# Row-tiled transposes and four-tile output steps in a fused attention and expert kernel, with a reordered opening

## The diff under test

- The turns of a and r, b and k, and u and v: 8 transposes of 128 rows become 16 of 64 rows, and the two halves go to different PSUM banks. The consumers read each half from its own bank.
- The turn of w: the w rows of two batches now lie on both partition halves, so 8 transposes of 64 rows become 4 of 128.
- `make_z`: each matmul with 64 output rows becomes two with 32.
- `make_y` and `turn_state`: r is stored plainly (`rT`) and no longer block by block with zeros (`rbd`); each head contracts over its own 40 rows, and heads of even and odd pairs go to different banks and crossed halves. `scale_y` and `copy_state` read the result in three parts instead of one, in turns with each other.
- The diagonal blocks for GpSimd are gathered ahead of the masks (`gather_low`, `gather_high`), and `blk` has three buffers.
- In the opening the order of work is changed on SyncE, TensorE, ScalarE and VectorE; in the loop `make_x1` stands ahead of `turn_w`.

```diff
         P, X, C = 128, self.PAIRS, self.C
-        self.w_raw = sb("w_raw", [P, X, 2, DP])
+        self.w_raw = sb("w_raw", [P, X // 2, 2, DP])
         self.ar_raw = sb("ar_raw", [P, X, 2, DP])
         self.bk_raw = sb("bk_raw", [P, X, 2, DP])
         self.uv = [sb(f"uv{h}", [P, X, 2, DP]) for h in range(2)]
         self.zv = [sb(f"zv{h}", [P, X, 2, D]) for h in range(2)]
         self.azk = [sb(f"azk{h}", [P, X, 2, C]) for h in range(2)]
-        self.rbd = [sb(f"rbd{x}", [P, X, 2, C]) for x in range(2)]
+        self.rT = [sb(f"rT{x}", [P, X, C]) for x in range(2)]
         self.sT = [sb(f"sT{h}", [P, X, D]) for h in range(2)]
         self.st = [sb(f"st{h}", [P, X, D]) for h in range(2)]
         self.zeros = sb("zeros", [P, 1])
...
-        D = self.w.shape[3]
-        out = self.w_raw[0:self.C].rearrange("t x q e -> t (x q) e")[:, :, 0:D]
-        return [(self.loaded_w, out, self.rows(self.w, n))]
+        D, C = self.w.shape[3], self.C
+        return [(self.loaded_w, self.w_raw[C * b:C * (b + 1)].rearrange("t x q e -> t (x q) e")[:, :, 0:D],
+                 self.tokens(self.w, n)[b].rearrange("h t e -> t h e")) for b in range(2)]
 
     def ar_loads(self, n):
         D, C = self.w.shape[3], self.C
...
-        def of_head(n, q, rows=slice(0, P)):
+        def of_half(n, q, rows=slice(0, P)):
 
             return (its_first, its_second)[q](n)[rows].rearrange("s (x t) -> s x t", x=X)
 
@@ -244,8 +249,30 @@
         def solved(n, q, at, odd):
             return by_head(its_first(n), solved_rows(q, at, odd))[:, odd::2, :]
 
-        def rbd_of(n):
-            return spare[n - 2] if 2 <= n < OPENING else rbd[n % 2]
+        def rT_of(n):
+            return spare[n - 2] if 2 <= n < OPENING else rT[n % 2]
+
+        def crosswise(n, x, q, lo, cols):
+
+
+            odd = x % 2
+            at = lo + x // 2 * cols
+            return (its_first, its_second)[odd](n)[half_rows(q ^ odd, D), at:at + cols]
+
+        def its_y(n, x, q):
+            return crosswise(n, x, q, 0, C)
+
+        def its_state(n, x, q):
+            return crosswise(n, x, q, X // 2 * C, D)
+
+        def uncrossed(n, lo, cols):
+
+            def part(bank, rows):
+                return bank[rows, lo:lo + X // 2 * cols].rearrange("e (x t) -> e x t", x=X // 2)
+
+            yield slice(0, E), part(its_first(n), slice(0, E))
+            for q in range(2):
+                yield half_rows(q, D), part(its_second(n), half_rows(1 - q, D))
 
         def half_rows(q, count=DP):
             return slice(DP * q, DP * q + count)
...
             return (2 * BLK - 1) * (n + 1 if n < 2 else 3 if n < OPENING else n)
+
+        def lane_slot(n):
+            return (2, 0, 1, 2)[n] if n < OPENING else n % 2
 
         def window_steps(n):
             return n + 1 < WINDOWS, n + 2 < WINDOWS
...
                 at = inverted(n) - (2 * BLK - 1)
-                halves = slice(n % 2, n % 2 + count)
-                x, mine = blk[:, halves], inv[:, halves]
+                at_lane = lane_slot(n)
+                x, mine = blk[:, at_lane:at_lane + count], inv[:, n % 2:n % 2 + count]
                 wait(pool, inverse_turned, n + count - 2)
                 nc.gpsimd.tensor_copy(mine, inv_unit[:].unsqueeze(1).broadcast_to([P, count, BLK, X])).then_inc(solve, 1)
                 pool.wait_ge(lanes_filled, n + count)
...
-                pe.wait_ge(loaded_w, 16 * (n + 1))
+                pe.wait_ge(loaded_w, 32 * (n + 1))
                 if n <= OPENING:
                     wait(pe, rows_copied, n - 1)
+                    if n == 1:
+                        pe.wait_ge(decayed, 1)
                 elif n == OPENING + 1:
                     pe.wait_ge(masked_ak, 2 * n)
                     pe.wait_ge(blocks_copied, 2 * n)
                 else:
                     pe.wait_ge(rows_copied, n)
-                for x in range(X):
-                    last = nc.tensor.transpose(its_second(n)[0:E, x * C:(x + 1) * C], pair(w_raw, x, slice(0, C)),
-                                               ident[0:C, 0:C])
+                for x in range(X // 2):
+                    last = nc.tensor.transpose(its_w(n)[0:E, x * P:(x + 1) * P], pair(w_raw, x), ident[:])
                 last.then_inc(turned_w, 1)
 
             def turn_ar(n):
                 pe.wait_ge(loaded_ar, 32 * (n + 1))
-                pe.wait_ge(decayed, n + 1)
+                if n:
+                    pe.wait_ge(decayed, n + 1)
                 if n <= OPENING:
                     wait(pe, x_copied, n - 1)
                 else:
@@ -717,15 +749,19 @@
                     if n == OPENING + 1:
                         pe.wait_ge(x_copied, n)
                 for x in range(X):
-                    last = nc.tensor.transpose(its_both(n)[0:E, x * P:(x + 1) * P], pair(ar_raw, x), ident[:])
+                    for z in range(2):
+                        last = nc.tensor.transpose(of_half(n, z, slice(0, E))[:, x], pair(ar_raw, x, half_rows(z)),
+                                                   ident[half_rows(z), half_rows(z)])
                 last.then_inc(turned_ar, 1)
 
             def turn_bk(n):
                 pe.wait_ge(loaded_bk, 64 * (n + 1))
                 pe.wait_ge(scaled_a, 2 * (n + 1))
-                pe.wait_ge(r_apart, 2 * (n + 1))
+                pe.wait_ge(r_apart, n + 1)
                 for x in range(X):
-                    last = nc.tensor.transpose(its_both(n)[0:E, x * P:(x + 1) * P], pair(bk_raw, x), ident[:])
+                    for z in range(2):
+                        last = nc.tensor.transpose(of_half(n, z, slice(0, E))[:, x], pair(bk_raw, x, half_rows(z)),
+                                                   ident[half_rows(z), half_rows(z)])
                 last.then_inc(turned_bk, 1)
 
             def cross(n):
@@ -734,7 +770,7 @@
                     for z in range(2):
                         for q in range(2):
                             rows = half_rows(q, D)
-                            last = nc.tensor.matmul(of_head(n, q, half_rows(z))[:, x], bkT[n % 2][rows, x, z, :],
+                            last = nc.tensor.matmul(of_half(n, q, half_rows(z))[:, x], bkT[n % 2][rows, x, z, :],
                                                     azk[n % 2][rows, x, q, :], start=True, stop=True)
                 last.then_inc(crossed, 1)
 
@@ -764,8 +800,11 @@
                 for x in range(X):
                     for q in range(2):
                         rows = slice(0, P if q == 0 else E)
-                        last = nc.tensor.matmul(its_z(n)[half_rows(q), x * D:(x + 1) * D], azk[half][rows, x, q, :],
-                                                zv[half][rows, x, q, :], start=True, stop=True)
+                        for at in range(2):
+                            mine = slice(BLK * at, BLK * (at + 1))
+                            last = nc.tensor.matmul(its_z(n)[half_rows(q)][mine, x * D:(x + 1) * D],
+                                                    azk[half][rows, x, q, mine], zv[half][rows, x, q, :],
+                                                    start=True, stop=True)
                 last.then_inc(z_made, 1)
 
             def solve_block(n, at, signal):
...
                 for x in range(X):
-                    last = nc.tensor.transpose(its_both(n)[0:E, x * P:(x + 1) * P], pair(uv[half], x), ident[:])
+                    for z in range(2):
+                        last = nc.tensor.transpose(of_half(n, z, slice(0, E))[:, x], pair(uv[half], x, half_rows(z)),
+                                                   ident[half_rows(z), half_rows(z)])
                 last.then_inc(turned_uv, 1)
 
             def add_state(n):
...
-                            last = nc.tensor.matmul(of_head(n, q, half_rows(z))[:, x], uvT[rows, x, half_rows(z)],
-                                                    rbd_of(n)[rows, x, q, :], start=True, stop=True)
+                            last = nc.tensor.matmul(of_half(n, q, half_rows(z))[:, x], uvT[rows, x, half_rows(z)],
+                                                    rT_of(n)[rows, x], start=True, stop=True)
                 last.then_inc(read_made, 1)
 
             def make_y(n):
@@ -847,12 +888,13 @@
                 wait(pe, st_copied, n - 1)
                 for x in range(X):
                     for q in range(2):
-                        nc.tensor.matmul(its_first(n)[half_rows(q, D), x * C:(x + 1) * C], st[half][0:E, x, :],
-                                         rbd_of(n)[0:E, x, q, :], start=x == 0, stop=False, skip_group_check=True)
+                        rows = half_rows(q, D)
+                        nc.tensor.matmul(its_y(n, x, q), st[half][rows, x, :], rT_of(n)[rows, x],
+                                         start=x < 2, stop=False, skip_group_check=True)
                 for x in range(X):
                     for q in range(2):
-                        last = nc.tensor.matmul(its_first(n)[half_rows(q, D), x * C:(x + 1) * C], bk_row[half][:, x, q, :],
```

(112 more changed lines are left out.)

192 lines of the change are left out of this document (102 added, 90 removed).

## What the kernel has to compute

```python
def _attn_ref(r, k, v, w, a, b):          # all (4, 8, 768, 40), float32
    state = np.zeros((B, H, D, D))
    for t in range(S):
        y[:, :, t] = np.einsum('bhd,bhde->bhe', rt, state)
        Sa = np.einsum('bhde,bhe->bhd', state, at)
        state_decay = state * wt[:, :, None, :] - np.einsum('bhd,bhe->bhde', Sa, bt)
        state = state_decay + np.einsum('bhd,bhe->bhde', vt, kt)
    return y

def _moe_ref(x, w1, w2, w3, w_out):       # d_model 320, d_ff 1024
    return ((x @ w1) * (x @ w2) @ w3) @ w_out

def _moe2_ref(x, w_in, w_out):            # d_ff 2048
    h = np.maximum(x @ w_in, 0.0)
    return h * h @ w_out
```

## The kernel as it stood

| what | value |
|---|---|
| time, median of 3 | 1025.86 us |
| the profiled execution | 1025.72 us, span 1024.0 us |
| PE / PEld busy over the span | 96% / 81% |
| DVE / ACT / POOL busy | 63% / 42% / 44% |
| PE busy in 0 to 150 us | 125.94 us |
| PE busy in 150 to 300 us (the first expert tile) | 141.23 us |
| PE busy in 300 to 900 us | 595.51 us |
| PE busy in 900 to 1024 us | 117.82 us |
| granted TensorE clock, 75 to 125 us | 0.89, then 0.86 of full speed |
| granted TensorE clock, 300 to 900 us | 1.00 |

### One profiled run, no edit

The page is one execution under the profiler, slowest core; times in us unless marked ns, Lnnn a source line. Parts: engine busy times, 40 slices in busy tenths (PEclk is TensorE's granted clock), DMA queues, the critical chain, the costliest instruction groups (busy, mean ns, idle before and its releaser), DMA issues.

```text
span 1024.0 us, 32228 instructions
## 1 busy us (share of the span) xinstructions
PE 980.6 (96%) x13312; PEld 825.2 (81%) x13312; DVE 640.9 (63%) x1053; ACT 427.3 (42%) x884; POOL 449.6 (44%) x1468
## 2 busy tenths in 40 slices
PE   5988889999899999999999999999999999999998
PEld 5776767778797888897888897888887878888797
DVE  6876566777865666666567666567567565342333
ACT  3443443455543344444344444344444344332332
POOL 4777734626527336347346346346356355100000
PEclk8999899999999999999999999999999999999999
DMA  9954566666886774766775757665757744555552
GB/s 179 183 139 92 143 160 200 182 160 212 241 224 182 177 156 130 199 150 175 160 170 131 190 152 187 156 158 141 190 146 200 155 121 127 177 189 180 157 164 77
DMA packets 267408, 169.34 MB, mean 165 GB/s; under 512 B 199680, under 2 KB 229376, under 8 KB 267264
## 3 DMA queue, kind: packets, MB, share of 16 engines
q1 hardware_dynamic: 267264, 167.29, 63.9%
HBM read 141.03 MB, written 26.21 MB: 163 GB/s over the span
## 4 chain that ended last, share of the span: by engine, by line
PE 76%; DVE 6%; issue 2%; ACT 2%; ACTq 0%; DVEq 0%
PE aside L876 31%; PE moe_bank L963 17%; PE moe_bank L948 8%; PE both L840 2%; PE both L850 2%; PE both L737 2%; PE both L854 2%; PE both L767 2%; PE both L775 1%; PE both L750 1%; PE both L818 1%; PE both L826 1%; PE both L863 1%; PE both L720 1%; PE both L704 1%
## 5 line engine op out<-in xcount | busy, mean ns | idle before, releaser
L677 POOL TENSOR_TENSOR inv_tmp<-blk,inv 128x60 f32<-128x60 f32 (+26 forms) x713 | 204.6, 287 | 367.4 <-DVE blk L1476 313.2
L680 POOL TENSOR_TENSOR inv<-inv,inv_tmp 128x60 f32<-128x60 f32 (+26 forms) x713 | 229.6, 322 | 55.8
L963 PE MATMUL moe_bank<-v_ring,h_hi 128*128 128x320 f32 x768 | 176.9, 318 | 0.0
L876 PE MATMUL aside<-xT_hi,w_ring 128*128 128x512 f32 x480 | 149.1, 408 | 3.5 <-DVE h_lo L1545 3.5
L876 PE MATMUL aside<-x2T_hi,w_ring 128*128 128x512 f32 x480 | 148.1, 406 | 4.2 <-DVE h_lo L1545 4.1
L1555 DVE SCALAR_TENSOR_TENSOR aside<-aside,left 128x512 f32<-128x512 f32 x96 | 66.7, 695 | 113.8 <-ACT left L1263 113.8
L963 PEld LDWEIGHTS moe_bank<-v_ring,h_hi 128*128 128x128 f32 x768 | 128.8, 189 | 5.4
L1545 DVE TENSOR_TENSOR h_lo<-aside,h_hi 128x512 fp32r<-128x512 f32 x144 | 97.5, 677 | 51.3 <-ACT h_hi L1255 50.5
L1255 ACT CAST h_hi<-aside 128x512 fp32r<-128x512 f32 x144 | 84.6, 587 | 94.4 <-DVE aside L1555 49.1
L963 PE MATMUL moe_bank<-v_ring,h_lo 128*128 128x320 f32 x384 | 119.1, 310 | 0.0
L1263 ACT ACTIVATE left<-aside 128x512 f32<-128x512 f32 x96 | 57.4, 598 | 112.6 <-PE aside L876 112.3
(11 more groups left out here) (147 smaller groups left out, 1466.6 us busy)
## 6 DMA issues: line engine op xcount, KB each, us to landing
w_ring<-gate_rows SPq DMA_DIRECT2D x40, 640.0 KB, 4.6
w_ring<-win_rows SPq DMA_DIRECT2D x40, 640.0 KB, 4.1
v_ring<-wout_rows SPq DMA_DIRECT2D x80, 320.0 KB, 3.1
v_ring<-fold_rows SPq DMA_DIRECT2D x48, 320.0 KB, 4.0
gate_rows<-w_ring SPq DMA_DIRECT2D x8, 640.0 KB, 6.3
win_rows<-w_ring SPq DMA_DIRECT2D x8, 640.0 KB, 4.8
wout_rows<-v_ring SPq DMA_DIRECT2D x16, 320.0 KB, 5.6
stage<-in_moe_w SPq DMA_DIRECT2D x8, 512.0 KB
```

The costliest lines, as they stand in the source:

```text
L677: nc.gpsimd.tensor_tensor(tmp, x[:, :, j, 0:j].unsqueeze(3).broadcast_to(shape), mine[:, :, j:j + 1, lo:X].broadcast_to(shape), ALU.mult). ...
L680: nc.gpsimd.tensor_tensor(mine[:, :, 0:j, lo:X], mine[:, :, 0:j, lo:X], tmp, ALU.add).then_inc(solve, 1)
L876: last = nc.tensor.matmul(bank(use), w, x, start=n == 0, stop=n == len(terms) - 1)
L963: last = nc.tensor.matmul(bank(f"o{s}")[:, 0:M], h[at % RING][:, s * P:(s + 1) * P], weights[:, rest * M:(rest + 1) * M], start=f == 0 and ...
```

## Timing with the edit

The edit saved 1.3% of the run time.

The changed kernel takes 1013.18 us (median of 6 runs, 1009.77 to 1017.88) beside 1026.03 us before: a ratio of 0.9873, 95% interval 0.9847 to 0.9900. The forecast was 996 us with a range of 981 to 1010 us. The way was right, the size was not: 13 us came and 30 were counted on.

What follows compares the result with a forecast made beforehand. TensorE was taken to bound the kernel; 0.14 + 0.65 + 0.47 + 0.19 = 1.45 us a window, 29 us for 20 windows, counted as 25, plus 5 us: 1025.9 - 30 = 996 us, range 981 to 1010 us.

Steps and rivals of the forecast that it cites:

- The step on the three big turns: Turns by 64-row transposes: overlap on different row halves takes each from 0.87 to 0.6-0.7 us, about 0.65 us a window together.
- Output and state together: First half of the output from 1.02 to about 0.55 us, state's turn from 0.61 to 0.42 us: 0.47 + 0.19 a window.
- The turn of w: TensorE's turn of w as 4 transposes of 128 rows: from 0.58 to about 0.44 us, 0.14 us a window.
- The z step: Twice the records on TensorE, 64 at 0.013 to 0.017 us: 0.85 to 1.1 for 0.93 us, no gain.
- The step on the opening: GpSimd's 31.2 us of waits for lanes, shortened by earlier lanes, the third buffer and shorter TensorE steps: 5 us less.
- The step from 150 to 300 us: TensorE idles 9 us behind VectorE and ScalarE there; part of the saving becomes waiting, so 25 us counted instead of 29.
- The other side named in the prediction: 64-row transposes do not overlap, 16 take 1.16 us for 0.87; net 0.5 us a window more, 1036 us; chance slower 0.08.

Runs made afterwards that it cites:

- Stores first: Changed kernel with SyncE's stores of y 2 and 3, then both x loads, ahead of two folded-row loads and staged load 11: 1009.26 us, ratio 0.9825.
- a third edit: Changed kernel with the two heads of odd pairs taken in the other order in the second half of the output step: alone 1012.06 us, ratio 0.9877.

## Looking back

### Why the prediction was wrong

The kernel became 13 us faster (1013.2 for 1026.0 us, ratio 0.9873) because TensorE sets the time of its interleaved loop and its steps became shorter: in the late loop a window takes 451.9/12 us instead of 465.9/12, 1.17 us less. The largest part is the output and the turn of the state on four tiles: with these two over all rows again, in a kernel that keeps the number of instructions but adds both heads of a pair, so that its output is not the reference's, the late loop took 0.46 us a window more and the kernel 1021.8 us, beside 1027.4 before the change on the same chip. It was not the 30 us of the forecast for three reasons.

**The step on the three big turns (0.87 to 0.6-0.7 us each, 0.65 us a window together) failed.** The durations themselves were right, or better: 0.59 us. With the turns of b, k and of u, v at 128 rows again the kernel took 1010.7 us, no slower, and the two turns proved worth 0.09 us a window in the late loop, near the limit of what it resolves. What was missed lies at the two ends of the step, where TensorE changes between matmuls over all rows and matmuls on tiles. By the starts of the single records, the 64-row transposes go through at twice the rate: a pair every 0.055 us for one 128-row transpose every 0.109, which takes 0.32 us off the turn of b and k. But the last expert matmul is followed by the turn after 0.24 us instead of 0.15, and the first weight load of the next expert piece starts 0.15 us behind the last transpose and no longer together with it. In the chain of waits this shows as an expert piece of 1.95 or 2.01 us for 1.76 or 1.85. It is the kind of tile ahead and not the length of the step: when the 64-row transposes were put in an order with hardly any overlap, the turn was as long as the old one (0.86 us) and the piece behind it still 2.02 us. The Trainium skill, TensorEngine Tiling (Array Packing), Key Properties, says that a change of tiling mode drains TensorE; the 0.09 to 0.12 us that each change costs in the starts here agree with it. Of the 0.20 us a window that the chain leaves for the two turns, about half went into waits of TensorE for VectorE, which rose from 0.2 to 2.4 us over 12 windows.

The same happened inside the output step. Its first half went from 1.02 to 0.59 us as predicted from the cross products' rate, but the second, which I left at 0.90, went to 1.02; it was 0.90 again only when the first half ran over all rows, and not when its own order was changed. The gap between the halves was 0.15 us with four tiles ahead and 0.05 without. Output and state together are worth 0.46 us, where 0.66 were counted.

The turn of w did not fall to 0.44 us: it moves the same 512 columns and took 0.58 us in both forms. Undone alone it changed the late loop by 0.03 us a window, which is within what the late loop varies by. The z step, from which I expected nothing, fell from 0.93 to 0.73 us and is worth 0.17 us a window.

**The step on the opening (5 us less) had the wrong sign, +4.0 us.** I read that GpSimd waited 31.2 us for lanes, 14.6 of it at the start, and took the rest as savings. The start was 13.4 us; the 14.6 us were a wait at the end of the opening, after 130 us, and only about 3 us lay between the inversions. GpSimd did begin 2.7 us earlier, and lost 2.3 us of it because VectorE turned the second inverse behind a state that was not ready; moving that one call let the loop start 2.4 us earlier and gave 1010.4 us. At the end SyncE issued the store of the last y 7.5 us after it was scaled, behind loads of weights and the first load of x. The folding of w3, which had filled TensorE there, was already done, so TensorE stood for 8.01 us waiting for x (5.8 in a second profile). Stores first alone gave 1009.3 us. Both, with a third edit of no effect on the step it aimed at, gave 1004.2 us and a loop that starts at 140.5 us instead of 148.2. With the opening in its old order and the new steps the kernel took 1011.2 us and the loop started at 145.8 us, still 1.6 us later than before the change: the old order would not have brought the 5 us either. Why the new steps cost the opening these 1.6 us is open; each start is from one profile, and two profiles of the changed kernel differ by 0.8 us.

**The step from 150 to 300 us (4 us taken off for waits behind VectorE and ScalarE) was too small.** From the first `turn_rows` of the loop to the last 13 windows the gain was 1.3 us, where 1.17 us a window would have given 7. TensorE's busy time did fall there by 6.6 us, and 5.3 us came back as idle time. 3.9 us of that are stalls in the middle of the read step and of the turn of the state, with no wait of the program, and 1.0 us is a longer wait of the turn of u and v for ScalarE, which was itself held up by a DMA of weights. The largest stall, 2.06 us at 328.7 us, stands at the same record in all nine profiled executions with this number of TensorE instructions, and in none of the six with another number. With two of the turns, the z step or the turn of w put back, this stretch took 238.4, 239.2 and 239.7 us instead of 243.1. The run that puts back the turn of w has more TensorE instructions and no stall, so it is where they fall and not how many they are. That TensorE waited there for its next block of instructions is likely, since nothing of the program waits, but it is not shown.

The chain of one late window adds up. The three turns give 0.84 us, the output and the state 0.47 and the z step 0.20; the pieces behind the three turns take back 0.51. The forecast had no term for the other thing that changed: `make_x1` now stands ahead of the turn of w, so the expert piece that stood behind the four-tile solve step stands behind 128-row transposes and takes 1.76 us instead of 1.96, of which 0.09 are lost again in the next solve step. That makes 1.11 of the 1.14 us between the two chains. The parts undone one by one (0.46, 0.09, 0.17, 0.03 and 0.19 us for a and r, the last with waits of VectorE in it) add to 0.94 of 1.17 us a window. By the chain 0.11 of the missing 0.23 us is the new place of `make_x1`, which no run undid; the rest is not settled, and each edit also moved the waits, so the parts need not add up.

The other side named in the prediction, that 64-row transposes do not overlap, did not come: 16 of them take 0.59 us alternating and 0.86 us one half after the other.

### What to carry to other kernels

Price a step on sub-tiles together with its two ends: a change between tiles and the full array cost about 0.1 us each way here. A turn that saved 0.32 us by the rate of its transposes kept 0.12 of it, while the output and the state, longer and next to each other, kept 0.47 of 0.59. The order of steps has a price too: an expert piece behind 128-row transposes took 0.2 us less than behind a four-tile step. When an opening is reordered, follow one chain to its last consumer: filler taken from the end and a store issued behind loads that could wait cost more than the earlier start of GpSimd gave. When a wait is counted as a saving, find out when it happens; a total and a longest wait do not say it.

### What the runs showed of the hardware

- 64-row transposes of this kind start every 0.055 us on one row half. Alternating between the row halves they start in pairs 0.004 us apart, a pair every 0.055 us, so the two row tiles run side by side at the full factor of two against one 128-row transpose every 0.109 us. The step as a whole gains less (0.59 for 0.87 us in the chain, step and piece behind it 2.60 for 2.72 us), because of the gaps at its ends.
- Between a matmul over all rows and one on tiles the starts lie 0.09 to 0.12 us further apart than without such a change, in either direction: 0.15 for 0.05 us inside the output step and from there to the state's turn, 0.15 for 0.03 us behind the turn of b and k, 0.24 for 0.15 us ahead of it.
- A stall of 1.4 to 2.2 us in the middle of a step, with no wait of the program, comes back at the same record in all nine profiled executions with the same number of TensorE's instructions, and goes with small changes of that number. The Trainium skill, Runtime: NRT & Kernel Launch, Instruction fetch mechanics, says that crossing a 16 KiB block of instructions is mostly hidden. The profile's instruction queue agrees with the block (116 packets, 1.90 MB); whether this stall is such a crossing that was not hidden no run here shows.
- In the slice from 125 to 150 us, where TensorE was busy for 12.22 of 25 us, its mean granted clock was 0.66 of full speed, between the two levels of 1.2 and 2.4 GHz; with 22.67 us busy before the change it was 0.93.
